# Delta-rule attention and two expert layers on one core: transposes ahead of masks, A u0 in one piece

**Profile.** One profiled execution on the slowest core, in us unless ns is written; L12 is line 12 of the kernel. 1 busy time (PEld: TensorE's weight loads), 2 busy tenths in 40 slices (PEclk: granted clock), 3 DMA queues, 4 the chain that ended last, 5 costly groups with the idle time before them and its releaser, 6 DMA issues. The chain is left out here.

```text
span 1711.1 us, 36213 instructions
## 1 busy us (share of the span) xinstructions
PE 1642.4 (96%) x15206; PEld 1464.8 (86%) x15206; DVE 654.5 (38%) x1193; ACT 436.8 (26%) x852; POOL 279.9 (16%) x404
## 2 busy tenths in 40 slices
PE   5999999999997999999999999999989999999999
PEld 4788888888886999999999999999978888888887
DVE  5777667776642332222222222222253222222221
ACT  3333333333332212211121111111143222222222
POOL 4654444444410210300003000000000000000000
PEclk9889889888899999999999999999999999999999
DMA  6335434333217523112211111211031000000000
GB/s 137 64 85 131 96 89 107 88 89 89 58 57 240 185 99 123 37 38 74 111 38 50 62 37 65 74 38 37 0 105 34 20 17 3 19 0 18 0 19 19
DMA packets 171736, 113.31 MB, mean 66 GB/s; under 512 B 82224, under 2 KB 151216, under 8 KB 171600
## 3 DMA queue, kind: packets, MB, share of 16 engines
q1 hardware_dynamic: 171600, 111.33, 22.2%
HBM read 92.43 MB, written 18.87 MB: 65 GB/s over the span
## 5 line engine op out<-in xcount | busy, mean ns | idle before, releaser
L1171 DVE SCALAR_TENSOR_TENSOR hl<-ebank,hh 128x512 fp32r<-128x512 f32 x168 | 116.4, 693 | 497.1 <-ACT hh L1134 497.1
L1134 ACT ACTIVATE hh<-ebank 128x512 fp32r<-128x512 f32 x168 | 100.7, 599 | 577.5 <-PE ebank L1202 577.5
L1202 PE MATMUL ebank<-w2h,hh 128*128 128x384 f32 x672 | 226.3, 337 | 0.0
L1200 PE MATMUL ebank<-w2l,hh 128*128 128x384 f32 x672 | 226.1, 336 | 0.0
L1201 PE MATMUL ebank<-w2h,hl 128*128 128x384 f32 x672 | 225.5, 336 | 0.0
L1200 PEld LDWEIGHTS ebank<-w2l,hh 128*128 128x128 f32 x672 | 126.2, 188 | 6.5
L1201 PEld LDWEIGHTS ebank<-w2h,hl 128*128 128x128 f32 x672 | 126.2, 188 | 6.1
L1396 DVE TENSOR_TENSOR prod<-gbank,gate 128x512 f32<-128x512 f32 x72 | 49.7, 690 | 208.4 <-ACT gate L1343 208.4
L1202 PEld LDWEIGHTS ebank<-w2h,hh 128*128 128x128 f32 x672 | 126.1, 188 | 0.0
L1321 POOL COPY stage<-acc 128x1536 f32 (+1 forms) x5 | 7.4, 1475 | 600.7 <-POOLq L1060 323.6
L1200 PE MATMUL ebank<-room,w1h 128*128 128x512 f32 x252 | 98.6, 391 | 4.3 <-DVE w1l L1158 4.3
(11 more groups left out here) (173 smaller groups left out, 3341.6 us busy)
## 6 DMA issues: line engine op xcount, KB each, us to landing
room<-x_hi SPq DMA_DIRECT2D x12, 768.0 KB, 4.3
room<-x_lo SPq DMA_DIRECT2D x12, 768.0 KB, 5.8
xh<-x_hi SPq DMA_DIRECT2D x12, 768.0 KB, 4.3
xl<-x_lo SPq DMA_DIRECT2D x12, 768.0 KB, 5.9
brep<-in_beta SPq DMA_DIRECT2D x24, 256.0 KB, 5.7
k_raw<-in_k SPq DMA_DIRECT2D x12, 384.0 KB, 4.0
v_raw<-in_v SPq DMA_DIRECT2D x12, 384.0 KB, 6.3
q<-in_q SPq DMA_DIRECT2D x12, 384.0 KB, 6.1
```

Of the source, the lines that this page charges most:

```text
L1134: nc.scalar.activation(hs[i][0][:, :], bank[i][:, :], ACT.Relu).then_inc(hh_done, 1)
L1171: nc.vector.scalar_tensor_tensor(out=hs[i][1][:, :], in0=bank[i][:, :], scalar=0.0, in1=hs[i][0][:, :].bitcast(F32), op0=ALU.max, op1=ALU. ...
L1200: mm(dst, stat[0], mov[1], start=first, stop=False)
L1202: return mm(dst, stat[0], mov[0], start=False, stop=last)
```

**Old kernel.**

- time, median of 3: 1719.73 us
- profiled execution: 1712.86 us
- its span: 1711.1 us
- mean granted clock of TensorE: 0.968
- TensorE busy: 1642.4 us (96%)
- VectorE busy: 654.5 us (38%)
- ScalarE busy: 436.8 us (26%)
- GpSimd busy: 279.9 us (16%)

**Task.**

```python
# attention: q, k, v (4, 8, 768, 48), beta (4, 8, 768)
k_n = k / (norm(k) + 1e-06)
for t in range(S):
    y[:, :, t] = q[:, :, t] @ state
    v_old = k_n[:, :, t] @ state
    state = state + beta[:, :, t] * outer(k_n[:, :, t], v[:, :, t] - v_old)
# then, on 3072 tokens x 384: four experts, relu(x @ w1[e]) @ w2[e], weighted and summed (F = 1024)
# then the gated layer: (sigmoid(x @ w_gate) * (x @ w_val)) @ w_out  (F = 1536)
```

**Patch.** It reorders steps in `slot`, and splits two steps in two. On VectorE the sum into S (L687) is now a step of its own, "sum", behind "s"; the row sum of the squared keys (L695) is a step "lengths", behind the second doubling step. The "first" transposes stand behind the first sum and ahead of the second query masks; the second sum stands in the next window, behind its first doubling step. A u0 (parts a and b) is one piece for each half, and both query transposes stand behind the fourth doubling step.

```diff
             pre("value", w, p, None)
             both("l0")
+            if w > 1:
+                rec("sum", w - 2, p, 1)
             r("u0", 0)
             moe("weigh", m - 1, 0)
             n("square")
             down(m - 1, 1, 0, 1)
             both("l1")
+            n("lengths")
             r("u0", 1)
...
             n("unit", 1)
             r("au_a", 0)
-            pre("turn_q", w, p, 0)
+            r("au_b", 0)
             up(0)
             moe("low", m, 0)
             both("l3")
-            r("au_b", 0)
+            pre("turn_q", w, p, 0)
             pre("turn_q", w, p, 1)
             up(1)
             moe("low", m, 1)
             both("l4")
             both("blocks")
             both("quads")
-            r("au_a", 1)
             n("turn", 0)
             rec("z", w, p, 0)
             both("m32y")
+            r("au_a", 1)
             r("au_b", 1)
...
             pre("product_q", w, p, 0)
             r("s", 0)
+            r("sum", 0)
+            n("first", 0)
+            n("first", 1)
             down(m, 0, 2, 3)
             pre("product_q", w, p, 1)
             r("s", 1)
-            n("first", 0)
-            n("first", 1)
...
-                    if step == "s":
+                    if step == "sum":
                         dve.wait_ge(ds_rdy, 2 * w + o + 1)
...
-                    if step == "square":
+                    if step == "lengths":
                         dve.wait_ge(ksq_done, w + 1)
```

More of the change, by code:

```diff
@@ L208, in r @@
             def r(step, o):
-                if w > 0 and not (step == "s" and w == NW - 1):
+                if w > 0 and not (step in ("s", "sum") and w == NW - 1):
                     rec(step, w - 1, 1 - p, o)
@@ L279, in slot @@
             r("s", 1)
-            n("first", 0)
-            n("first", 1)
         def run(lev, rec, pre, moe):
-            for step, which in (("square", None), ("norm", None), ("unit", 0), ("unit", 1),
+            for step, which in (("square", None), ("lengths", None), ("norm", None), ("unit", 0), ("unit", 1),
                                 ("turn", 0), ("turn", 1), ("product", 0), ("product", 1),
```

**Effect.** The edit saved 2.9% of the run time.

| | before | after |
|---|---|---|
| time, median of 4 | 1720.68 us | 1669.12 us (1666.19 to 1677.48) |
| profiled execution, its span | 1712.86 us, 1711.1 us | 1666.19 us, 1664.4 us |
| mean granted clock | 0.968 | 0.993 |

The ratio is 0.9707, with a 95% interval of 0.9663 to 0.9751: the change takes off 50 us. (One more run of the kernel before is counted here than ahead of the prediction.)

A forecast was written before the change was run, and what follows sets the result against it. It took TensorE, busy almost without a break in the attention windows, as the bound: 1719.7 - 20 (wait) - 47 (clock) + 11 (VectorE) = 1664 us, set at 1670 us for windows still at low clock; range 1652 to 1705 us.

The forecast's parts named there:

- The wait goes: At the first doubling step of each window: TensorE's 1.98 us wait for VectorE's transposes disappears, about 20 us less.
- The clock comes back: Behind each window's wait: most of the granted clock returns, 4.3 us per window, 47 us in 11 windows.
- VectorE gives back: First to fifth doubling step: VectorE's some 13 us of work against TensorE's 12 costs 1 us per window, 11 us.
- The regrouping of A u0 and of the query transposes is neutral: In the attention windows: moving the query transposes and A u0 neither helps nor costs TensorE.
- The sum, 1664 us: Whole kernel: 1719.7 less 20 for the wait, less 47 for the clock, plus 11 given back by VectorE.
- the hedge to 1670 us: Whole kernel: the forecast raised from 1664 to 1670 us because some windows might stay at the low clock.
- The rival: Second or fifth doubling step: wait moves there, grows 1 us per window, clock stays low, about 1731 us; slower overall 0.07.

**Why the prediction came out right, and where its terms were off.**

The prediction gave 1670 us (1652 to 1705); the measured time is 1669.12 us, against 1720.68 us before. The main cause of the 50 us is that from the third attention window on TensorE no longer sits idle for 1.98 us at the end of a window, and that its granted clock therefore no longer falls to half for most of the next 10 us. Of the two, the clock is the larger part: with the wait left in place but filled with 17 throwaway matmuls per window, the kernel took 1682.0 us, 39 us less than before (35 to 50 us by the interval of the ratio). Moving the two transposes ahead of the second query masks, and nothing else, took 1678.6 us.

- **The wait goes, 20 us: it went in nine windows of eleven, and is worth less.** The prediction held that GpSimd has the input of the transposes ready long before. It read that in one late window; in the first two GpSimd delivers late, and waits of 0.74 and 1.82 us are left with the low clock behind them. With the wait filled, the stretch from the first doubling step of window 1 to that of window 3 takes 72.9 us, with the full change 74.9 us. In the eight windows from the third on the full change takes 286.6 us against 299.7 us with the wait filled, which is 1.63 us per window for a wait of 1.98 us. By the medians, wait and everything given back come to 1682.0 - 1669.1 = 13 us.
- **The clock comes back, 47 us: right mechanism, sized too large; 39 us.** The interval of the filled kernel's ratio, 35 to 50 us, doesn't exclude 47 us; the traces speak for the smaller number. Two errors add up. It was read from one window, in which 12 x 0.43 = 5.2 us' worth was lost, as in 8 of the 11 windows; in two only 12 x 0.14 = 1.7 us' worth of work was lost (0.86 over 12 us), in one the clock was at half for the whole 12 us. Over all eleven the lost share is 8 x 12 x 0.43 + 2 x 12 x 0.14 + 12 x 0.50 = 50.6 us, not 11 x 5.1 = 56 us. And of the 50.6 - 5.2 = 45.4 us lost in the first ten of these windows the filled wait got back 406.0 - 372.6 = 33.4 us, which is 74%, where the prediction took 4.3 / 5.1 = 84%; 50.6 x 0.74 = 37 us is near the 39 us of the run times.
- **VectorE gives back 1 us per window, 11 us: it hardly does, and the reason was wrong.** In the eight windows from the third on TensorE waits for VectorE three times, 0.42 us each. The prediction counted the moved sum of squares as a burden between the first and the fifth doubling step. It is the other way: at its old place it held VectorE for 0.65 us of waiting and 0.95 us of work ahead of the masks of the second step, which, once the first wait was gone, made TensorE wait 0.39, 0.38 and 0.27 us at the third step of the window that was looked at. With the transposes and this sum moved, and nothing else, the kernel took 1670.9 us against 1678.6 us with the transposes alone, and the mean of the eight windows from the third on was 35.6 instead of 36.3 us.
- **The regrouping of A u0 and of the query transposes is neutral: right.** Alone it took 1716.3 us (ratio 0.9975, 0.9946 to 1.0005); the full change without it took 1665.3 us.
- **The sum, 1664 us, and the hedge to 1670 us.** The clock term was 8 us too large (47 against 39). The wait less what is given back was 4 us too small (20 - 11 = 9 against 13), and that only because a too large wait and a too large give-back stand against each other. The hedge, some windows still at the low clock, came true in the first two windows. That 1669 us lies so near is in part luck.
- **The rival, that the wait only moves to the second or fifth doubling step with the clock still low, 1731 us: did not happen.** From the third window on idle times of 0.2 to 0.6 us did appear, and one of 1.35 us that the profile puts down to no engine, but the clock stayed at 1.00.

**What to carry to other kernels.**

An idle gap of TensorE should be priced with the stretch behind it, not by its own length: look at the granted clock in the 10 us after each wait, for all repetitions and not for one. The length of the gap alone doesn't tell: gaps of the same length at other places left the clock up here. To price wait and clock apart, fill the wait with throwaway matmuls, which leaves every dependency where it was. And when a step is moved ahead on an engine that works in order, look at what now stands in front of the next one that the bottleneck needs: a sum that waits for another engine is better placed behind masks than ahead of them.

**What the runs showed of the hardware.**

The wait ahead of the first doubling step, 1.83 us once and 1.98 us ten times in a TensorE stream that is about 95% busy, had the granted clock fall to 0.50 (1.2 GHz) behind it 11 times in 11, and again 11 times in 11 in the kernel with the regrouping alone. In 8 of the first 11 the clock was low for 0.43 x 12 / 0.5 = 10.3 us of the next 12 us, in two for 3.4 us, in one for all 12, while TensorE was busy for 94% of those stretches or more. After waits of 1.23 us the clock fell in 5 cases of 10, and stayed at 1.00 (2.4 GHz) in the others, at the same place of the same code. I had expected a shorter wait either to trip it or not.

Other idle times of that length left the clock alone. With the full change less the regrouping, 1.98 us of idle time at 140 us, inside a doubling step, had a clock of 1.00 behind it. In the kernel after, so did 2.27 us ahead of the expert's matmuls at 454 us, while with the transposes and the sum of squares moved 2.23 us at the same place had 0.64 behind it from 452 to 456 us. What makes the difference, the work around the gap or its moment, no run here shows. The time lost shows in single matmuls: the one of 128x384 from `w2half` takes 0.52 us behind the wait and 0.34 us at full clock.

The Trainium skill, page "TensorE: Matmul & The Clock Gate", section "A second HAM failure mode: psum-queue depth-cycling", tells of a kernel whose small idle times between groups of matmuls make the clock swing between its two levels and cost throughput. The traces here agree, though here the idle time comes from VectorE: 1.98 us of it per 41 us, and a granted clock of 0.86 to 0.90 over 100 us, which returned to 1.00 with the idle time filled.
